# Batch 0 of a fused attention and expert kernel: where its first products wait, and how far its two products stand apart

## The diff under test

RAMP = 8 is new. TensorE waits for the gate's weights in the first gate_logits and no longer before the first step. On VectorE the low part of G's first block is made after both halves of the softmax sums, and the low part of A signals each half. On ScalarE the high part of G's first block comes before the copy of the scores, and the two high parts of A before the first chunk of the output weights. The first product of step 0 is put in another order, with a wait for each half of each part. The clock loop before it has 17 rounds (before: 12). The second product stands two steps behind the first up to step 8; step 9 has none; from step 10 on it stands three behind.

```diff
--- before.py
+++ after.py
@@ -55,6 +55,7 @@
 
 
     LAG = 3
+    RAMP = 8
     GR = 4
 
 
@@ -236,6 +237,7 @@
         first_exp = sem("first_exp")
         first_back = sem("first_back")
         first_A_hi = sem("first_A_hi")
+        first_A_lo = sem("first_A_lo")
         a_shifted = sem("a_shifted")
         a_exp = sem("a_exp")
         a_ready = sem("a_ready")
@@ -745,12 +747,12 @@
                 act.wait_ge(first_shifted, h + 1)
                 nc.scalar.activation(a[:, 512 * h:512 * (h + 1)], a[:, 512 * h:512 * (h + 1)], ACT.Exp, scale=SCALE
                                      ).then_inc(first_exp, 1)
+            make_G_hi(0, 0)
             copy_scores(0)
-            make_G_hi(0, 0)
-            chunk_hi_of(0)
             for h in range(2):
                 act.wait_ge(first_back, h + 1)
                 nc.scalar.copy(A_hi[0][:, h, :], a_back[:, 512 * h:512 * (h + 1)]).then_inc(first_A_hi, 1)
+            chunk_hi_of(0)
             chunk_hi_of(1)
 
             for c in range(FC * (B + 1)):
@@ -918,7 +920,6 @@
                     link(nc.vector.tensor_reduce(mx, a3, AX.X, ALU.max))
                     nc.vector.tensor_tensor(a3, a3, mx.unsqueeze(2).to_broadcast(half), ALU.subtract
                                             ).then_inc(first_shifted, 1)
-                make_G_lo(0, 0)
                 for h in range(2):
                     a3, _, sm = of(h)
                     dve.wait_ge(first_exp, h + 1)
@@ -927,11 +928,12 @@
                     link(nc.vector.reciprocal(sm, sm))
                     link(nc.vector.tensor_tensor(a3, a3, sm.unsqueeze(2).to_broadcast(half), ALU.mult))
                     nc.vector.transpose(a_back[:, 512 * h:512 * (h + 1)], a[:, 512 * h:512 * (h + 1)]).then_inc(first_back, 1)
+                make_G_lo(0, 0)
                 for h in range(2):
                     dve.wait_ge(first_A_hi, h + 1)
-                    last = nc.vector.tensor_tensor(A_lo[0][:, h, :], a_back[:, 512 * h:512 * (h + 1)], A_hi[0][:, h, :],
-                                                   ALU.subtract)
-                last.then_inc(A_lo_made, 1)
+                    nc.vector.tensor_tensor(A_lo[0][:, h, :], a_back[:, 512 * h:512 * (h + 1)], A_hi[0][:, h, :],
+                                            ALU.subtract).then_inc(first_A_lo, 1)
+                dve.sem_inc(A_lo_made, 1)
 
             def make_A_lo(b):
                 dve.wait_ge(A_hi_made, b)
@@ -1225,6 +1227,8 @@
 
             def gate_logits(t):
 
+                if t == 0:
+                    pe.wait_ge(gate_w_loaded, 16)
                 if t < B:
                     pe.wait_ge(y_copied, C * (t + 1))
                 else:
@@ -1263,14 +1267,26 @@
                 o = PH[c % 2][:, 0:width(t)]
                 fs = slice(f * P, (f + 1) * P)
                 if t < B:
-                    if f == 0:
+                    if f == 0 and t > 0:
                         pe.wait_ge(A_lo_made, t + 1)
-                    if f % 4 == 0:
+                    if f % 4 == 0 and c > 0:
                         pe.wait_ge(G_lo_made, NB * t + f // 4 + 1)
                     hi, lo = A_hi[t % 2], A_lo[t % 2]
-                    for r in range(2):
-                        for q, (l, m) in enumerate(((G_hi, hi), (G_hi, lo), (G_lo, hi))):
-                            last = mm(o, l[:, r, fs], m[:, r, :], r == 0 and q == 0, r == 1 and q == 2)
+                    if c == 0:
+
+                        for r in range(2):
+                            pe.wait_ge(first_A_hi, r + 1)
+                            mm(o, G_hi[:, r, fs], hi[:, r, :], r == 0, False)
+                        pe.wait_ge(G_lo_made, 1)
+                        for r in range(2):
+                            mm(o, G_lo[:, r, fs], hi[:, r, :], False, False)
+                        for r in range(2):
+                            pe.wait_ge(first_A_lo, r + 1)
+                            last = mm(o, G_hi[:, r, fs], lo[:, r, :], False, r == 1)
+                    else:
+                        for r in range(2):
+                            for q, (l, m) in enumerate(((G_hi, hi), (G_hi, lo), (G_lo, hi))):
+                                last = mm(o, l[:, r, fs], m[:, r, :], r == 0 and q == 0, r == 1 and q == 2)
                 else:
                     if f == 0:
                         pe.wait_ge(sread_copied, B)
@@ -1376,12 +1392,14 @@
             keep_clock(4)
             pe.wait_ge(win_loaded[0], 16)
             make_G(0, 0)
-            keep_clock(12)
+            keep_clock(17)
             pe.wait_ge(consts_made, 5)
-            pe.wait_ge(gate_w_loaded, 16)
             for c in range(FC * (B + 1)):
                 first_product(c)
-                if c >= LAG:
+                if c <= RAMP:
+                    if c >= LAG - 1:
+                        second_product(c - LAG + 1)
+                elif c > RAMP + 1:
                     second_product(c - LAG)
                 side_work(c)
             for c in range(FC * (B + 1) - LAG, FC * (B + 1)):
```

## The program it belongs to

```python
# attention between x and state, both ways (scale = 1/8)
a     = softmax(scale * x @ state.T);   xread = a @ state
a2    = softmax(scale * state @ x.T);   sread = a2 @ x
x     = concat([xread, sread]) as rows of 512      # 8 * (512 + 32) tokens
# dense stage
h = x @ w_in                 # 512 -> 2048
g = h - tanh(h)
y = g @ w_out                # 2048 -> 512
# experts, one of 8 per token
logits = y @ w_gate;  e = argmax(logits)
out = softmax(logits)[e] * (relu(y @ w1[e]) @ w2[e])
```

## Baseline

| | |
|---|---|
| time, median of 3 runs | 1206.68 us (1205.55 to 1207.21) |
| span of the profiled execution (this one execution's own time) | 1206.2 us |
| TensorE matmul (PE) busy | 1161.8 us, 96% |
| TensorE weight load (PEld) busy | 912.9 us, 76% |
| VectorE (DVE) busy | 714.7 us, 59% |
| ScalarE (ACT) busy | 655.3 us, 54% |
| GpSimd (POOL) busy | 514.3 us, 43% |
| mean granted TensorE clock | 0.991 |

### One profiled run, no edit

One profiled execution on the slowest core, in us unless ns is written; L12 is line 12 of the kernel. 1 busy time (PEld: TensorE's weight loads), 2 busy tenths in 40 slices (PEclk: granted clock), 3 DMA queues, 4 the chain that ended last, 5 costly groups with the idle time before them and its releaser, 6 DMA issues.

```text
span 1206.2 us, 19527 instructions
## 1 busy us (share of the span) xinstructions
PE 1161.8 (96%) x6326; PEld 912.9 (76%) x6327; DVE 714.7 (59%) x952; ACT 655.3 (54%) x1147; POOL 514.3 (43%) x378
## 2 busy tenths in 40 slices
PE   5899999999999999999999999999999999999995
PEld 4577777777777777777777778888888888878884
DVE  3887898888987888889775769000505141472300
ACT  2777676676775767767755653333333333333332
POOL 2353234334343343333424246444546464554543
PEclk8999999999999999999999999999999999999998
DMA  8211201212012111120001425111424242462110
GB/s 323 66 68 38 70 1 38 70 38 71 1 38 70 38 37 34 38 70 1 15 21 53 139 96 164 60 40 44 147 79 139 80 136 75 134 218 84 62 44 33
DMA packets 54397, 89.68 MB, mean 74 GB/s; under 512 B 16832, under 2 KB 34882, under 8 KB 53316
## 3 DMA queue, kind: packets, MB, share of 16 engines
q1 hardware_dynamic: 35140, 68.76, 17.7%
q0 software_dynamic: 7568, 20.03, 4.9%
q10 hardware_dynamic: 11632, 0.15, 0.5%
HBM read 70.21 MB, written 20.02 MB: 75 GB/s over the span
## 4 chain that ended last, share of the span: by engine, by line
PE 79%; DVE 10%; ACT 3%; POOL 2%; DMA 2%; issue 2%; SPq 0%; ACTq 0%; DVEq 0%; POOLq 0%
PE ps L1177 74%; DVE u L1032 3%; PE ps L1434 3%; DVE u L1034 1%; DVE u L1029 1%; PE ps L1250 1%; POOL g_lo L581 1%; POOL xx L506 1%; DMA wg<-in_w_gate 1%; ACT u L670 1%; ACT u L667 1%; DVE G L944 1%; PE ps L1197 1%; ACT big L671 1%; DVE r L885 1%
## 5 line engine op out<-in xcount | busy, mean ns | idle before, releaser
L1177 PE MATMUL ps<-W,A 128*128 (+1 forms) x1872 | 447.0, 394 | 1.8 <-ACT A L719 1.3
L1177 PEld LDWEIGHTS ps<-W,A 128*128 128x128 f32 x1872 | 345.5, 188 | 71.7 <-issue 2.8
L581 POOL TENSOR_TENSOR g_lo<-u,g_hi 128x512 fp32r<-128x512 f32 (+1 forms) x144 | 178.1, 1237 | 412.0 <-PE ps L1177 264.9
L1177 PE MATMUL ps<-g_hi,wout 128*128 128x512 f32 x1024 | 337.7, 391 | 0.0
L1177 PEld LDWEIGHTS ps<-g_hi,wout 128*128 128x128 f32 x1024 | 192.2, 188 | 40.9
L1177 PE MATMUL ps<-A,G 128*128 128x512 f32 x768 | 208.4, 407 | 15.3 <-DMA wg<-in_w_gate 8.5
L1032 DVE COPY_PREDICATED u<-big,th 128x512 f32<-128x512 uint8 (+1 forms) x144 | 204.6, 1421 | 21.4 <-DVE u L1029 12.2
L1177 PEld LDWEIGHTS ps<-A,G 128*128 128x128 f32 x768 | 139.4, 191 | 84.5 <-issue 40.5
L1177 PE MATMUL ps<-g_lo,wout 128*128 128x512 f32 x512 | 199.2, 389 | 0.0
L1018 DVE CAST W<-xn 128x1024 fp32r<-128x1024 f32 x28 | 21.5, 767 | 269.6 <-PE ps L1177 269.4
L667 ACT ACTIVATE u<-ps 128x512 f32<-128x512 f32 (+1 forms) x144 | 83.0, 576 | 147.3 <-PE ps L1177 116.2
(11 more groups left out here) (182 smaller groups left out, 1170.5 us busy)
## 6 DMA issues: line engine op xcount, KB each, us to landing
xn<-in_w_experts SPq DMA_DIRECT2D x32, 512.0 KB
xr<-in_x_cols SPq DMA_DIRECT2D x16, 512.0 KB, 4.0
xn<-in_x_rows SPq DMA_DIRECT2D x8, 1024.0 KB, 5.4
x_rows<-xr SPq DMA_DIRECT2D x32, 256.0 KB, 4.2
sp<-in_w_experts SPq DMA_DIRECT2D x16, 512.0 KB
xr<-in_w_experts SPq DMA_DIRECT2D x16, 512.0 KB
win<-in_w_in SPq DMA_DIRECT2D x4, 1024.0 KB, 12.6
Araw<-in_w_out SPq DMA_DIRECT2D x6, 512.0 KB, 4.4
```

The source lines that it names most:

```text
L581: nc.gpsimd.tensor_tensor(g_lo[:, c % GR, 0:n], u[:, c % 2, 0:n], g_hi[:, c % GR, 0:n], ALU.subtract).then_inc(g_lo_made, 1)
L1177: return nc.tensor.matmul(o, l, r, start=start, stop=stop)
```

## Timing with the edit

Change in run time: -0.51%.

| | before | after |
|---|---|---|
| time, median of 5 runs | 1206.68 us (1205.55 to 1209.0) | 1202.34 us (1199.97 to 1202.54) |
| ratio of the runs, 95% interval | | 0.9949 [0.9937, 0.9962] |
| time of the profiled execution, its span | span 1206.2 us | 1199.97 us, span 1198.2 us |
| TensorE (PE) busy | 1161.8 us, 96% | 1162.0 us, 97% |
| mean granted TensorE clock | 0.991 | 0.996 |

The ratio makes the gain 6.2 us of 1206.68 (4.6 to 7.6). The forecast was 8.7 us (1198.0); the median of 1202.34 us lies 0.8 us above the range given, and the kernel before times the ratio (1200.5 us) lies within it. The profiled execution was the fastest of its five, so its span (8.0 us less) shows somewhat more than the median does.

The account below looks back on a forecast made before the run. TensorE was taken as the bound in the steady part, its start held by the wait for the gate's weights. Gains of 6.1, 2.0 and 1.5 us sum to 9.6, less 1.0 for short waits: 1198.0 us, range 1195.0 to 1201.5.

Parts of the forecast that it names:

- The first term: Start of TensorE's first product: right after the clock loop, at 20.7 us instead of 26.8, a gain of 6.1 us.
- The second and third term: First two products at full clock give back 2.0 us; second product of step 0 fills about 1.5 us idle.
- All work behind is in the same order and moves up as a whole: Everything after the changed start was claimed to keep its order and move up by the whole gain.
- The deduction of 1.0 us for short waits of the ramp: Early steps: low part of g takes about 4.0 of 4.3 us on ScalarE and GpSimd; 1.0 us taken off.
- The rival forecast of a slower kernel: Early steps: TensorE waits for g, about 1 us eight times, its clock falls; end about 1210 us; chance of slower 0.03.

## Afterwards

### Why the prediction was right in direction and too large in size

The forecast was 1198.0 us, 8.7 us less than before; by the ratio the gain was 6.2 us. A step here is one block of columns: a first product of six matmuls, from which the other engines make g, and a second product of twelve (2.7 us) that uses g, some steps behind it. A holds the softmax weights, kept as a high and a low part. "The ramp" is the part of the change that puts second products two steps behind instead of three up to step 8 and leaves step 9 without one.

**The main cause.** TensorE's first product waited for the gate's weights, 128 KB that nobody reads before batch 1, and which landed 12.2 us after their issue. The loads issued ahead of them come to some 8 MB; of these about 4 MB were still to be moved, an estimate from 14.57 us at 315 GB/s. Without that wait the first product starts at 19.92 us instead of 26.81, and these 6.9 us reach the end: the first expert product starts 7.5 us sooner (701.74 against 709.22 us). With the wait alone put back into the changed kernel the first product starts at 26.86 us and the time is that of before (ratio 1.0007, 0.9996 to 1.0017). By the Trainium skill's page DMA: Bandwidth & Descriptors (Queues, rings and completion order), a DMA engine takes up the descriptors of one ring in their order; the trace agrees, with 12.2 us for 128 KB while the DMA engines moved 361 GB/s (399 in the kernel after).

**The first term, an earlier start: right, 6.9 us against a forecast of 6.1.** It was read as the clock loop's end (the loop of transposes that TensorE runs while it has no work). The loop ended at 20.16 us rather than 20.6, and matmuls of the first product followed without a gap. The start scatters with what stands ahead of it: in the five executions of the changed kernel and of its variants without the gate's wait it lies between 19.9 and 21.2 us. Their mean of 20.5 makes the term 6.3 us, which is nearly all of the 6.2 us measured by the ratio. With the wait moved alone in the kernel before, the product starts at 23.43 us, behind the low part of A, so 3.4 us are the wait's and the other 3.5 us come from the rest of the change at the start. These second 3.5 us exist only once the first wait is gone.

**The second and third term, the clock (2.0 us) and filled idle time (1.5 us): real where they act, but almost nothing of them reaches the end.** The first two products did take 2.2 us less, 3.00 instead of 5.22. But the wait for VectorE before step 2 grew from 1.25 to 2.51 us, and the first product of step 2 came only 0.9 us sooner, counted from that of step 0 (6.53 us against 7.47). Counted in the same way, step 10 came 2.5 us sooner than before, and 1.0 us sooner with the distance of three steps kept throughout. So the full clock of the first two products gave about 1.0 us up to there, and the ramp, which fills a wait of 2.8 us before step 3, another 1.5. The lead at step 10, 6.9 + 2.5 = 9.4 us, is near the forecast's sum of 9.6 us by luck: the start gave 0.8 us more than forecast and the other two terms together 1.0 us less. At step 12 of these 2.5 us 0.2 are left, and from the first product to the first expert product it takes 682.4 us before, 681.8 and 681.9 us in two executions of the changed kernel: 0.6 us in all. Without the ramp the times are the same (ratio to the kernel before 0.9942 with and without it). In its two traces (one with an earlier split as well) 1.5 us of gain were left at 612 us, and a fall of the clock behind that place, which the traces with the ramp did not have, took 1.0 us back. So the ramp brought nothing here, and by the places it cost about 1 us ahead of 612 us.

**The step that failed: "All work behind is in the same order and moves up as a whole".** The order is the same, but the bound is not TensorE everywhere. From the first product of step 9 VectorE has an unbroken row of work: g of step 9, the split of an output weight chunk (0.68 + 1.22 us), the turn and maximum of batch 1's scores (1.24 + 1.22 us), g of step 10. Step 12 can't start before its end. This takes 14.5 to 14.7 us in every trace with the split at step 9, whether TensorE comes to it with a second product in hand or not. The lead of the ramp turned into a longer wait there, 3.20 us instead of 0.99. The wait stood in the trace of the kernel before, with 0.99 us, and the prediction passed over it. One run shows the cause: with the split moved to step 7 the stretch from step 9 to 12 took 13.0 us and the wait fell to 1.63 us; the ratio to the kernel before went from 0.9942 to 0.9916 (0.9904 to 0.9929), and of its lead the trace gives 1.6 us to the split and 1.5 us to a clock that stayed full behind step 2, where it had fallen in the changed kernel. A second run supports it: with that split and no ramp, the steps 9 to 16 went from 33.6 back to 35.2 us. Its ratio of 0.9932 (0.9916 to 0.9948) is not settled against 0.9916, for the intervals overlap, and it holds a fall of the clock before step 9 as well, behind the wait that the ramp fills.

**Why an earlier start passes this row of work and a better filling doesn't.** VectorE's row begins with the first product of step 9. The earlier start moves steps 0 to 9 and VectorE's row with them. The ramp puts one second product more ahead of step 9, and in the changed kernel what it fills does not pay for that: step 9 starts 62.37 - 19.92 = 42.5 us behind the first product, and 41.5 us without the ramp.

**The deduction of 1.0 us for short waits of the ramp: it named the wrong engines.** It was meant for the low part of g on ScalarE and GpSimd, with two steps between the products. The only wait for g between step 3 and step 11 was 0.22 us, at step 10. What took the gain was VectorE, with 2.3 us between steps 10 and 12. The rival forecast of a slower kernel rested on a wait of about 1 us in each early step and fell with it.

**From the trace to the median.** Start and dense stage together (all up to the first expert product) account for 7.5 us in one profiled execution and 6.8 us (709.2 - 702.4) in another; the ratios of two series say 6.2 us (4.6 to 7.6) and 7.0 us (5.4 to 8.6). The rest is scatter: from the first expert product to the end the eight traces have 495.5 to 498.0 us, in no order that goes with the edits. A single pair of executions can't be read to better than about 2 us here.

**What stays open.** In the changed kernel the first product starts where the clock loop ends, though in the variants the low part of A was made up to 0.7 us before that (20.68 us against 21.40 with the early split), and its high parts earlier still. Whether fewer than 17 rounds would start it sooner was not tried.

### What to carry to other kernels

A load that is awaited at the top of a loop "once for all" can come late by its place in the DMA queue, however small it is (here 12.2 us for 128 KB): await each load where it is first read, and look in the chain of waits for the loads that stand there without being used. Then split a forecast gain in two: what moves the start of all engines, which here passed every later bound, and what fills one engine better, which here lasted only up to the next wait of that engine for another one. Such a wait already in the profile before, even of 1 us, names an engine that may take the second kind back; shorten that engine's work ahead of it, or don't count on the filling.

### What the runs showed of the hardware that had not been expected

In three of the eight profiled executions (the kernel before with the wait moved, and both variants without the ramp) TensorE's granted clock fell to 0.50 in the midst of the dense stage, behind the same step (at 612 to 617 us), far from any edit. Stretches of the variant without the ramp around it:

```profile
606.00:613.60 7.60, 5.85 (x27) 4.57 (x27) 6.42 (x15) 3.79 (x9) 2.55 (x2) 1.00 0.01 3
613.60:617.00 3.40, 3.40 (x10) 2.62 (x9) 1.43 (x2) 1.20 (x3) 0.00 (x0) 0.50 0.00 0
617.00:624.00 7.00, 7.00 (x34) 5.83 (x33) 5.47 (x16) 4.01 (x8) 1.98 (x2) 1.00 0.00 1
```

Just before it TensorE waited 1.75 us for VectorE, as in the kernel before (1.8 us):

```profile
612.96 0.39 PE L1179 MATMUL ps<-seen,ones 128*128 128x8 f32 x2 [1.75 <-DVE seen L985]
613.21 2.56 PE L1179 MATMUL ps<-A,G 128*128 128x512 f32 x6
```

and the same place in the changed kernel, where the clock stayed full:

```profile
612.61 0.39 PE L1179 MATMUL ps<-seen,ones 128*128 128x8 f32 x2 [1.75 <-DVE seen L985]
612.85 1.64 PE L1179 MATMUL ps<-A,G 128*128 128x512 f32 x6
```

The granted clock of 0.50 is the lower level of 1.2 GHz; the six matmuls took 2.56 us instead of 1.64. From this place to the like one of the next step it took 10.3 us in these three executions and 8.7 us in the other five, 1.6 us more, of which 0.9 to 1.1 us were left at the first expert product. In the other five the clock stayed at 1.00 behind the same wait; that the wait is what lowered it was not tested. Before steps 2 and 3 the traces are more regular: behind the gap before step 2 the clock fell in both executions of the changed kernel, where it was 2.5 us long (0.86 over the stretch 26.8 to 38.7 us), and in none of the six others, where it was 1.2 to 2.2 us; behind the wait of 2.8 us before step 3 it fell in all four traces that have it, those without the ramp. The wait before step 12 of 3.2 us is again of the first kind: the clock stayed full behind it in both executions of the changed kernel, and fell with the gate's wait put back, where the first product of step 12 took 2.93 us instead of 1.66. So one and the same wait was followed here by up to 1.6 us lost to the clock, or by nothing, and two profiled executions can differ by that much at such a place. By the Trainium skill's page TensorE: Matmul & The Clock Gate (Part 1: The HAM clock gate), the number of matmuls at the low clock at the start of a kernel varies from run to run of the same kernel; the traces here show such variation in mid-kernel too.
